# Scores of attention pairs 2 to 5 from float32r halves on row tiles, and a later schedule for w_out and tile 0's output

### What is the reference?

```python
# q, k, v: (4, 12, 448, 64)
scores = cap * tanh(q @ k.T / sqrt(64) / cap)
attn = softmax(scores)                      # sum + 1e-9
x = (attn @ v).transpose(0, 2, 1, 3).reshape(1792, 768)
h = x @ w_in                                # 768 x 1024
solu = h * softmax(h)
ln = (solu - mean) / sqrt(var + 1e-6) * g_ln
out = ln @ w_out                            # 1024 x 768
```

### What does the change do?

Pairs 2 to 5 (`EARLY` to `PLAIN`) are still loaded once, with both heads on the 128 rows. GpSimd now rounds their q and k and subtracts, in two steps before their scores (`split_early_k`, `split_early_q`); the four halves of a pair lie in the second half of `wout_hi` or `wout_lo`, which w_out's chunks need only later. Their scores are three float32r products a head in place of one in float32. `WOUT_SLOT` is spread later, loads of w_in are issued one slot later and those of w_out two slots later than the slot of the split before, the second head of pairs 7 (from slot 19 to 20) and 6 (from 11 to 13) is split later, and tile 0's first output half is half made in round 1 and half in round 2, its second half in slots 2 and 3 of round 2 (before: all of the first half in round 1, the second in slots 0 to 2 of round 2). Input chunks of rounds 1 and 2 and outputs of round 2 move to later slots.

```diff
+EARLY = 2
...
 TAIL = len(ROUND) - 1
 IN_TILE_0 = {11: [(0, 0)], 12: [(0, 1)], 15: [(1, 0)], 16: [(1, 1)], 19: [(2, 0)], 20: [(2, 1)], 23: [(3, 0)], 24: [(3, 1)],
              26: [(4, 0)], 27: [(4, 1)], 28: [(5, 0), (5, 1)]}
-IN_0 = {1: {(0, 0): (0, 1), (2, 0): (2, 3), (3, 0): (4, 5)},
-        2: {(2, 1): (0,), (3, 0): (1, 2, 3), (4, 0): (4, 5)},
+IN_0 = {1: {(0, 0): (0,), (2, 0): (1, 2), (3, 0): (3,), (4, 0): (4, 5)},
+        2: {(2, 0): (0,), (4, 0): (1, 2, 3), (5, 0): (4, 5)},
         6: {(0, 0): (0, 1), (0, 1): (2, 3), (1, 0): (4, 5)},
         7: {(0, 0): (0, 1), (0, 1): (2, 3), (1, 0): (4, 5)}}
 TURN = {1: (3, 1), 2: (4, 1), 6: (1, 1), 7: (1, 1)}
-IN_1 = {1: {(4, 0): (0, 1), (6, 0): (2, 3), (7, 0): (4, 5)},
-        2: {(5, 0): (0, 1), (6, 0): (2, 3, 4), (7, 0): (5,)},
+IN_1 = {1: {(6, 0): (0, 1), (7, 0): (2, 3), (8, 0): (4, 5)},
+        2: {(6, 0): (0, 1, 2), (7, 0): (3, 4, 5)},
         6: {(1, 1): (0,), (2, 0): (1, 2), (2, 1): (3, 4), (3, 0): (5,)},
         7: {(2, 0): (0, 1), (2, 1): (2, 3), (3, 0): (4, 5)}}
-OUT_0 = {1: {(8, 0): (0, 1, 2), (10, 0): (3, 4, 5), (11, 0): (6, 7)},
-         2: {(7, 1): (0, 1), (8, 0): (2, 3, 4, 5), (9, 0): (6, 7)},
+OUT_0 = {1: {(10, 0): (0, 1), (11, 0): (2, 3)},
+         2: {(8, 0): (0, 1, 2, 3), (9, 0): (4, 5), (10, 0): (6, 7)},
          6: {(3, 0): (0,), (3, 1): (1, 2, 3), (4, 0): (4, 5), (4, 1): (6, 7)},
          7: {(3, 1): (0, 1), (4, 0): (2, 3, 4), (4, 1): (5, 6, 7)}}
 OUT_1 = {1: {},
-         2: {(10, 0): (0, 1, 2, 3), (11, 0): (4, 5, 6, 7)},
+         2: {(10, 1): (0, 1), (11, 0): (2, 3, 4, 5, 6, 7)},
          6: {(5, 0): (0, 1, 2, 3), (5, 1): (4, 5, 6, 7)},
          7: {(5, 0): (0, 1), (5, 1): (2, 3), (6, 0): (4, 5), (6, 1): (6, 7)}}
-OUT_TILE_0 = {(0, 0): (0, 1, 2, 3), (1, 0): (4, 5), (2, 0): (6, 7)}
+REST_0 = {(0, 0): (4, 5, 6), (1, 0): (7,)}
+REST_1 = {(2, 1): (0, 1, 2), (3, 0): (3, 4, 5, 6, 7)}
 def form(t):
...
 H_SLOT = [max(IN_TILE_0)] + [ROUND[t] + max(IN_1[form(t)])[0] for t in range(1, TAIL)]
 TURN_SLOT = [ROUND[t] + TURN[form(t)][0] for t in range(1, TAIL)]
-OUT_0_SLOT = [ROUND[t] + max(OUT_0[form(t)])[0] for t in range(1, TAIL)]
-OUT_1_SLOT = [ROUND[2] + max(OUT_TILE_0)[0]] + [ROUND[t + 1] - 1 for t in range(2, TAIL)]
+OUT_0_SLOT = [ROUND[2] + max(REST_0)[0]] + [ROUND[t] + max(OUT_0[form(t)])[0] for t in range(2, TAIL)]
+OUT_1_SLOT = [ROUND[2] + max(REST_1)[0]] + [ROUND[t + 1] - 1 for t in range(2, TAIL)]
 WIN_SLOT = [3, 7, 11, 15, 19, 23]
-WOUT_SLOT = [21, 25, 28, 29, 31, 33, 35, 36]
+WOUT_SLOT = [21, 25, 27, 31, 32, 35, 36, 38]
 FIRST_BATCH = NQ * PLAIN + NQ
-def split_slot(n):
-    return {PLAIN: 9, PLAIN + 1: 17}.get(n, NQ * (n - 1))
+def split_slot(n, e):
+    return {PLAIN: (9, 13), PLAIN + 1: (17, 20)}.get(n, (NQ * (n - 1), NQ * (n - 1) + 2))[e]
 def round_of(slot):
...
             return tuple(x_ring[:, 2 * (n % 3) + i, S:RING] for i in range(2))
+        def early(n):
+            w = (wout_hi, wout_lo)[n % 2]
+            return tuple(w[:, FC // 2 * DM + i * S:FC // 2 * DM + (i + 1) * S] for i in range(4))
         def lnt_of(t, g):
...
         def splits_before(slot):
-            return sum(2 * (slot > split_slot(n)) + 2 * (slot > split_slot(n) + 2) for n in range(PLAIN, PAIRS))
+            return sum(2 * (slot > split_slot(n, e)) for n in range(PLAIN, PAIRS) for e in range(2))
         def inv_steps(n):
...
         @block.sync
         def _(sp):
             def load_plain(n):
-                if n >= 3:
+                if n >= EARLY + 3:
+                    sp.wait_ge(early_split, 2 * (n - EARLY - 2))
+                elif n >= 3:
                     sp.wait_ge(scores_done, NQ * (n - 2))
                 for dst, src in zip(plain(n), (qT, kT)):
                     sp.dma_start(dst, src[2 * n:2 * n + 2].rearrange("h d s -> (h d) s")).then_inc(plain_in[n % 3], 16)
...
                 if g == 2 and n > 0 and n + 1 < PAIRS:
                     load_v(n + 1)
                 for m in range(PLAIN + 1, PAIRS):
-                    if slot == split_slot(m - 1) + 1:
+                    if slot == split_slot(m - 1, 0) + 1:
                         load_qk(m, 0)
-                    if slot == split_slot(m - 1) + 3:
+                    if slot == split_slot(m - 1, 1) + 1:
                         load_qk(m, 1)
-                if slot in WIN_SLOT[:-1]:
-                    load_win(WIN_SLOT.index(slot) + 1)
+                if slot - 1 in WIN_SLOT[:-1]:
+                    load_win(WIN_SLOT.index(slot - 1) + 1)
                 if slot == 12:
                     load_wout(0)
                     load_wout(1)
-                if slot in WOUT_SLOT[:-2]:
-                    load_wout(WOUT_SLOT.index(slot) + 2)
+                if slot - 2 in WOUT_SLOT[:-2]:
+                    load_wout(WOUT_SLOT.index(slot - 2) + 2)
             store(TAIL - 2, 1)
             for t in range(TAIL - 1, TILES):
                 store(t, 0)
...
                 pool.tensor_tensor(q_mix[j][low, e, :], q_raw[e][low, :], f32(q_mix[j][low, e, :]),
                                    ALU.subtract).then_inc(qk_split, 1)
+            def split_early_k(n):
+                (q, k), (q_hi, _, k_hi, k_lo) = plain(n), early(n)
+                pool.wait_ge(plain_in[n % 3], 32 * (n // 3 + (n % 3 > 0)))
+                if n >= EARLY + 2:
+                    pool.wait_ge(scores_done, NQ * (n - 1))
+                settle()
+                pool.tensor_scalar(k_hi, k, 1.0, 1.0, ALU.mult, ALU.mult).then_inc(early_rounded, 1)
+                pool.tensor_scalar(q_hi, q, 1.0, 1.0, ALU.mult, ALU.mult).then_inc(early_rounded, 1)
+                pool.wait_ge(early_rounded, 2 * (n - EARLY) + 1)
+                pool.tensor_tensor(k_lo, k, f32(k_hi), ALU.subtract).then_inc(early_split, 1)
+            def split_early_q(n):
+                (q, _), (q_hi, q_lo, _, _) = plain(n), early(n)
+                pool.wait_ge(early_rounded, 2 * (n - EARLY) + 2)
+                pool.tensor_tensor(q_lo, q, f32(q_hi), ALU.subtract).then_inc(early_split, 1)
             def round_win(i, slot):
                 pool.wait_ge(win_in, 16 * (i + 1))
                 if splits_before(slot) > 0:
...
             def round_wout(i, slot):
                 pool.wait_ge(wout_in[i % 2], 16 * (i // 2 + 1))
                 pool.wait_ge(gain_in, 16)
+                if i == FC // 2:
+                    pool.wait_ge(scores_done, NQ * PLAIN)
                 if splits_before(slot) > 0:
                     pool.wait_ge(qk_split, splits_before(slot))
                 settle()
...
                 for c in range(DC):
                     if slot == NQ * c + 6:
                         split_x01(c, slot)
+                for n in range(EARLY, PLAIN):
+                    if slot == NQ * (n - 1) - 1:
+                        split_early_k(n)
+                    if slot == NQ * (n - 1):
+                        split_early_q(n)
                 for n in range(PLAIN, PAIRS):
-                    if slot == split_slot(n):
+                    if slot == split_slot(n, 0):
                         round_qk(n, 0)
                         split_k(n, 0)
                         split_q(n, 0)
-                    if slot == split_slot(n) + 2:
+                    if slot == split_slot(n, 1):
                         round_qk(n, 1)
                         split_k(n, 1)
                         split_q(n, 1)
...
                 if t > 0:
                     act.wait_ge(out_stored[n], 16 * t)
                 if t == 0:
-                    act.wait_ge(wout_split, FC)
+                    act.wait_ge(wout_split, FC - 1)
                 act.copy(out_sb[n], out_bank(t, n)).then_inc(out_copied, 1)
             act.dma_start(cap_sb[:, 0:1], cap).then_inc(cap_in, 16)
...
                     pe.wait_ge(q_first, 16)
                 elif n == 0:
                     pe.wait_ge(k_rest, 16)
+                elif n < EARLY:
+                    pe.wait_ge(plain_in[n % 3], 32 * (n // 3 + (n % 3 > 0)))
                 elif n < PLAIN:
-                    pe.wait_ge(plain_in[n % 3], 32 * (n // 3 + (n % 3 > 0)))
+                    pe.wait_ge(early_split, 2 * (n - EARLY + 1))
                 elif g == 0:
                     pe.wait_ge(qk_split, splits_until(n, 1))
                 if group > FIRST_BATCH:
...
                 elif group >= 2:
                     pe.wait_ge(tanh_done, group - 1)
                 keys = slice(g * QT, (g + 1) * QT)
-                for e in range(2):
-                    dst = score_bank(group)[0:QT, e, 0:S]
-                    if n < PLAIN:
-                        q, k = (a[e * D:(e + 1) * D, :] for a in plain(n))
-                        last = pe.matmul(dst, k[:, keys], q, start=True, stop=True)
-                    else:
-                        q = q_mix[j][:, e, :]
+                if n < PLAIN:
+                    q, k = plain(n)
+                    terms = ((k, q),)
+                    if n >= EARLY:
+                        q_hi, q_lo, early_k_hi, early_k_lo = early(n)
```

(17 more changed lines are left out.)

### Where does the old version spend its time?

One profiled execution on the slowest core, in us unless ns is written; L12 is line 12 of the kernel. 1 busy time (PEld: TensorE's weight loads), 2 busy tenths in 40 slices (PEclk: granted clock), 3 DMA queues, 4 the chain that ended last, 5 costly groups with the idle time before them and its releaser, 6 DMA issues.

```text
span 439.2 us, 5988 instructions
## 1 busy us (share of the span) xinstructions
PE 420.7 (96%) x2116; PEld 314.6 (72%) x2116; DVE 289.3 (66%) x479; ACT 254.5 (58%) x291; POOL 184.2 (42%) x210
## 2 busy tenths in 40 slices
PE   4799999859999999999999999999999999999997
PEld 1233366547677769778687777876877878889997
DVE  6788899999666947656676666676676650654440
ACT  5999897745686657466464646667556612122221
POOL 2087746858763373561735608356080003220000
PEclk9999999988999999999999999999999999999999
DMA  7846531364332331231322313223210000001011
GB/s 218 210 139 215 152 112 57 104 176 137 107 116 67 105 100 43 82 102 50 96 59 82 102 40 93 75 81 103 63 40 19 18 19 36 1 0 38 18 37 54
DMA packets 25902, 36.97 MB, mean 84 GB/s; under 512 B 4368, under 2 KB 24080, under 8 KB 25872
## 3 DMA queue, kind: packets, MB, share of 16 engines
q1 hardware_dynamic: 25728, 36.59, 28.1%
q10 hardware_dynamic: 144, 0.00, 0.0%
HBM read 31.07 MB, written 5.51 MB: 83 GB/s over the span
## 4 chain that ended last, share of the span: by engine, by line
PE 83%; DVE 11%; issue 2%; ACT 2%; DMA 1%; SPq 0%; DVEq 0%; ACTq 0%
PE pv_ps L742 14%; PE out_ps L818 8%; PE h_ps L782 7%; PE out_ps L820 7%; PE out_ps L819 7%; PE h_ps L784 7%; PE h_ps L783 7%; PE s_ps L730 5%; PE s_ps L731 5%; DVE tile_sum L554 4%; PE s_ps L727 4%; PE s_ps L794 3%; DVE wout_lo L607 2%; ACT p L451 1%; PE pv_ps L820 1%
## 5 line engine op out<-in xcount | busy, mean ns | idle before, releaser
L451 ACT ACTIVATE p<-s_ps,cap_sb 112x896 f32<-112x896 f32 x96 | 96.3, 1003 | 76.8 <-PE s_ps L731 69.0
L554 DVE TRANSPOSE_TENSOR_REDUCE tile_sum<-p 128x28 f32<-128x896 f32 x96 | 105.9, 1105 | 34.1 <-ACT p L457 33.6
L457 ACT ACTIVATE p<-p,cap_sb 112x896 f32<-112x896 f32 x96 | 109.1, 1137 | 3.0
L742 PE MATMUL pv_ps<-p,v 112*64 112x448 f32 x384 | 77.5, 545 | 0.0
L818 PE MATMUL out_ps<-wout_hi,lnt_lo 128*128 128x384 f32 x168 | 58.8, 350 | 0.4 <-ACT out_rows L491 0.4
L730 PE MATMUL s_ps<-q_mix,k_lo 128*112 128x448 f32 x144 | 54.1, 376 | 5.1 <-POOL q_mix L363 4.8
L820 PE MATMUL out_ps<-wout_hi,lnt_hi 128*128 128x384 f32 x168 | 57.3, 341 | 0.0
L819 PE MATMUL out_ps<-wout_lo,lnt_hi 128*128 128x384 f32 x168 | 57.3, 341 | 0.0
L742 PEld LDWEIGHTS pv_ps<-p,v 112*64 112x64 f32 x384 | 25.4, 136 | 42.8 <-issue 42.5
L782 PE MATMUL h_ps<-win_hi,x_lo 128*128 128x512 f32 x132 | 54.8, 415 | 0.5 <-POOL x_lo L396 0.5
L731 PE MATMUL s_ps<-q_mix,k_hi 128*112 128x448 f32 x144 | 53.2, 369 | 0.0
(11 more groups left out here) (114 smaller groups left out, 660.3 us busy)
## 6 DMA issues: line engine op xcount, KB each, us to landing
q_raw<-qT SPq DMA_DIRECT2D x72, 112.0 KB, 2.6
k_raw<-kT SPq DMA_DIRECT2D x72, 112.0 KB, 2.6
v<-vP SPq DMA_DIRECT2D x48, 112.0 KB, 2.2
out<-out_rows SPq DMA_DIRECT2D x28, 192.0 KB, 1.9
solu<-w_in SPq DMA_DIRECT2D x6, 512.0 KB, 3.7
out_rows<-w_out SPq DMA_DIRECT2D x4, 384.0 KB, 3.2
wout_odd<-w_out SPq DMA_DIRECT2D x4, 384.0 KB, 3.3
x_ring<-qT SPq DMA_DIRECT2D x6, 224.0 KB, 3.2
```

The lines of the kernel that those rows point to most:

```text
L451: act.activation(p[group % PROBS][0:QT, :, :], score_bank(group)[0:QT, :, 0:S], ACT.Tanh, scale=cap_sb[0:QT, 3:4]).then_inc(tanh_done, 1)
L457: act.activation(rows, rows, ACT.Exp, bias=cap_sb[0:QT, 4:5], scale=cap_sb[0:QT, 1:2]).then_inc(exp_done, 1)
L554: dve.tensor_reduce(tile_sum[:, g, :], p[group % PROBS][:, :, :].rearrange("p e (b j) -> p (e b) j", j=32), AX.X, ALU.add, apply_transpose ...
L742: last = pe.matmul(pv_ps[e * D:(e + 1) * D, 0:S], v[n % 2][:, e, g, :], probs[0:QT, e, :], start=(g == 0), stop=(g == NQ - 1))
```

### How long did it take before?

| | before |
|---|---|
| time, median of 3 runs (lowest to highest) | 440.21 us (438.74 to 440.90) |
| the profiled execution: time, span | 440.98 us, 439.2 us |
| busy PE, DVE, ACT, POOL | 420.7, 289.3, 254.5, 184.2 us (96, 66, 58, 42%) |
| chain that ended last | PE 83%, DVE 11%, issue 2%, ACT 2%, DMA 1% |
| TensorE instructions | 2116 |

### What was predicted before the run?

TensorE's chain of waits was taken to bound 22 to 55 us, ScalarE just behind, and VectorE from 56 us. TensorE's 5.4 us saving was capped at 2.9, schedule moves zero: 440.2 - 2.9 = 437.3 us, between 433.8 and 441.0.

### Did it help?

New time over old: 1.0131, so slower.

| | before | after |
|---|---|---|
| time, median (lowest to highest) | 440.21 us (438.74 to 440.90) | 445.67 us (444.87 to 446.81) |
| profiled execution: time, span | 440.98, 439.2 us | 446.81, 445.0 us |
| busy PE, POOL | 420.7, 184.2 us | 421.7, 198.6 us |
| chain that ended last | PE 83%, DVE 11%, POOL none | PE 75%, DVE 10%, POOL 7% |

After over before is 1.0131, 95% interval 1.0095 to 1.0166: 5.5 us slower, where 2.9 us faster was forecast.

A forecast was written before the change was run, and what follows sets the result against it.

The forecast's parts named there:

- at zero together: Moving half of tile 0's first output half into round 2, plus the freer order of w_out loads: net 0 us.
- some 2 us: In round 2, where TensorE is full: 12 moved products of roughly 0.2 us could cost this back; not counted in the forecast.
- a group of scores: TensorE, 22 to 55 us: three float32r rounds side by side take about 0.60 us, 0.34 less; 5.4 us in 16 groups.
- ScalarE's pace: Tanh and exp take 2.13 us a group against TensorE's 2.31, capping the gain at 0.18 us a group, 2.9 us.
- strongest counter-case: GpSimd's 12.5 us of added subtractions, plus roundings, within some 35 us delay scores or tile 0's inputs: 443 us; slower 0.15.

### Why was the prediction wrong?

**The main cause is the new schedule.** The kernel went from 440.21 to 445.67 us, ratio 1.0131. With the schedule alone, all scores of pairs 0 to 5 in float32, it took 444.12 us against 439.10, ratio 1.0106. With the halves alone, in the old schedule, it took 441.18 us, ratio 1.0050. The largest single part of the schedule's loss is the place of one small instruction in GpSimd's queue, about 2.8 us.

**The step that failed.** The prediction put the moves of the schedule, the products moved into round 2 and the later loads of w_out, "at zero together", and named up to 2 us for the products as a possible cost. It counted TensorE's work and did not follow the in-order queue of GpSimd. Moving the last input chunks of tile 1 from slot 35 to 36 moves tile 1's inverse root on GpSimd from slot 37 to 38, in front of the second half of pair 10. There it waits 4.26 us for VectorE's statistics, TensorE idles 4.0 us for pair 10's scores, and behind the idle time the granted clock fell: the products for the output then followed each other every 0.32 us, and every 0.175 us with the clock back. With the root behind pair 10, and nothing else changed, the kernel took 442.44 us, ratio 1.0067 in place of 1.0131: about 2.8 of the 5.5 us were this one order (3.7 us by the traces).

**Round 2: the moved products and their packing.** From slot 40 to 52, round 2, the changed kernel with the root moved lost 5.4 us on the kernel before. 12 products of 0.175 us would be 2.1 us (an estimate; round 1 has these products less, and no run nets the two). The packing is the next part: the last chunks of an output half stood right ahead of the first chunk of the next half, which shares the PSUM bank and so waited 1.35 us for ScalarE's copy. With round 2's products in the slots of before the kernel took 440.08 us, ratio 1.0023, 1.9 us less. The prediction named "some 2 us" for the products and counted nothing of it. What the rest of round 2's loss consists of was not tried. Making all of tile 0's first output half in round 1 took 454.52 us, because TensorE waited 9.7 us for w_out's last chunk: the later slots in which w_out is rounded and subtracted force these products into round 2.

**What the loads gave.** The prediction had them inside its zero. In the profile before, TensorE waits 4.8 us at slot 36 for halves whose q and k were loaded late, behind a load of w_out that itself waited 4.5 us in the transfer queue. The changed kernel has no such wait, and from slot 35 to 36 it wins 5.7 us on that profile; the two kernels with halves and the old loads still wait 2.7 and 2.6 us there and win 0.9 and 1.0 us, so the wait was a long one in the profile of before. This part helps, and the schedule lost more than that elsewhere. No run moved the loads alone, so what they earn in a typical run is open.

**The halves: a size and a sign.** The prediction gave a group of scores 0.60 us in place of 0.94; it measured 0.80 in the chain. It took 2.9 us as the gain, the most that ScalarE's pace allowed; with 0.14 us less a group, 16 groups give 2.2 us at most (an estimate), so ScalarE's pace was not what capped it. By slot 22 the changed kernel was ahead by 0.3 us only, and by 1.0 us with halves for pairs 2 and 3 alone, since GpSimd delivered the halves of pairs 4 and 5 late (waits of TensorE of 0.3 and 1.3 us). Then came what the prediction told as its strongest counter-case: GpSimd, busy 35.76 of 40 us from 20 to 60 us (29.14 before), rounded w_in late, VectorE waited 5.6 us for it, tile 0's last x half was late and TensorE idled 2.6 us. It was put at 443 us, and the halves alone, in the old schedule, came to 441.2. With halves for pairs 2 and 3 only, VectorE's waits fell to 1.8 us, TensorE's to 0.5 us, and the kernel took 437.81 us, ratio 0.9974, 3.4 us less than with all four pairs. So the products on row tiles do pay, and GpSimd's backlog took that back.

The Trainium skill, "GPSIMD Engine Reference", section "Key points", says that for elementwise work VectorE is structurally about twice as fast as GpSimd. The trace agrees: GpSimd's undisturbed subtraction of 448 columns took 1.15 us, 2.6 ns a column, and VectorE's of 1024 columns 1.25 us, 1.2 ns a column.

**Sum.** 1.0131 (the whole) becomes 1.0067 with the root moved and 1.0023 with round 2's products back as well; halves for two pairs instead of four are worth 3.4 us, tried in the old schedule alone. The three were not put together.

### What carries over to other kernels?

Before work is moved by a slot, list what else is numbered by that slot on each in-order engine, and look at which wait it now stands in front of: one small instruction that waits can hold a whole stage. Idle time of an engine over the whole kernel is no room for new work: count its busy time in the stretch that gets it, and what in its queue others wait for. And take a change of many parts apart: here the halves alone cost 2.1 us and the moves around them alone 5.0 us.

### What did the runs show of the hardware?

- Three pairs of float32r products on two row tiles took 0.80 us in the chain and a pair of float32 products 0.94 us; six float32r products of 0.20 us one after the other would be 1.2 us, so the row tiles do run side by side. Within a group the trace has the two products of a pair start within 7 ns of each other (44 of 48 pairs), the second pair 0.30 us after the first, the third 0.20 us after the second, and the next instruction 0.30 us after that: from pair to pair it is the 0.20 us of a single product, and the rest of the 0.80 us lies at the two ends of the group. The Trainium skill, "TensorE: Matmul & The Clock Gate", section "Why this matters for your kernels", says that small products placed on distinct groups of rows run concurrently; the trace agrees, with 0.27 us a pair where two single products one after the other take 0.40.
- Instructions of GpSimd got longer beside VectorE's subtractions of two inputs from SBUF: in the changed kernel two roundings of 128 x 448 (L386 and L387) took 0.56 and 1.53 us. The timelines of GpSimd and of VectorE, which subtracted a chunk of w_in at the time (start, us, instruction):

```profile
45.22 0.56 POOL L386 TENSOR_SCALAR wout_lo<-x_ring 128x448 fp32r<-128x448 f32 x1
45.75 1.53 POOL L387 TENSOR_SCALAR wout_lo<-x_ring 128x448 fp32r<-128x448 f32 x1
```

```profile
45.29 1.57 DVE L639 TENSOR_TENSOR win_lo<-solu,win_hi 128x1024 fp32r<-128x1024 f32 x1 [2.32 <-POOL win_hi L401]
```

  The first rounding had begun 0.07 us ahead of VectorE's subtraction; the second began during it and ended 0.42 us after its end (45.29 + 1.57 = 46.86, 45.75 + 1.53 = 47.28). The Trainium skill, "GPSIMD Engine Reference", section "Key points", says that the two engines share SBUF interfaces and contend where VectorE reads two SBUF inputs; the rows agree.
- The granted clock fell to its lower level of 1.2 GHz behind idle times of TensorE of 2.6 and 4.0 us, and stayed at 2.4 GHz behind one of 1.4 us at slot 50. Behind the 2.6 us, the products with w_in came every 0.43 us from 72.25 us on, and every 0.23 us at the higher level. In the first 20 us the clock fell in some executions (0.91 in the changed kernel) and not in others (1.00 with the root moved), though the work there is the same: the two kernels differ only from slot 38 on.
